# An attention and two-MLP kernel with the order of weight conversions and early loads changed on ScalarE, GpSimd and SyncE

### What is the reference?

```python
# q, k, v: (8, 8, 576, 64); chunks of 64 tokens attend to themselves alone
scores = (1 / sqrt(64)) * matmul(q_c, k_c^T)
attn = exp(scores - max) / (sum + 1e-9)
x = matmul(attn, v_c)                      # as (4608, 512) tokens x model
h = x @ moe_w_in                           # (512, 2048)
x = (relu(h) ** 2) @ moe_w_out             # (2048, 512)
h = x @ moe2_w_in
g = where(h >= 1, h, where(h <= -1, 0, (h + 1) ** 2 / 4))
out = g @ moe2_w_out                       # (4608, 512)
```

### What was edited?

- ScalarE, first tile: the conversion of output-weight slice 1 moves from behind slice 0's hidden values to behind slice 1's relu and squares, ahead of the copies of q and k.
- SyncE: the q and k of the sixth group (number 5) are issued behind the wait for the first relu, no longer ahead of it.
- GpSimd, last tile of the first stage: input weights of step f - 1 (before: f) and then output weights of step f - 2, as on ScalarE; the load of the second pair's sums is issued ahead of the last two slices of output weights.
- ScalarE, start of the second stage: the copy of the first product comes ahead of the conversion of output-weight slice 14.

```diff
@@ sync
             load_early_qk(GROUPS, fifth_qk_loaded, fifth_qk_loaded)
+            sp.wait_ge(relu_done, 1)
             load_qk(5, 1)
-            sp.wait_ge(relu_done, 1)
             load_v(4, 0)
@@ gpsimd
             for f in range(FT + 2):
-                if f < FT:
-                    late_weights_in(f)
+                if 1 <= f <= FT:
+                    late_weights_in(f - 1)
+                if f == FT:
+                    pool.wait_ge(h_ready, FT * TILES)
+                    load_w_sums(1, 1)
                 if f >= 2:
                     late_weights_out(f - 2)
                 if f == 12:
                     pool.wait_ge(h_ready, FT * LAST_A + 12)
                     load_w_sums(0, 0)
-                if f == FT:
-                    pool.wait_ge(h_ready, FT * TILES)
-                    load_w_sums(1, 1)
@@ scalar, tile
+                    if isinstance(t, int) and (t, f) == (0, 1):
+                        weights_out(1)
                     if attends and not past(t, 1) and f == 1:
                         copy_q(GROUPS)
                         copy_k(GROUPS)
...
-                    if isinstance(t, int) and t == 0 and f + 1 < FT:
+                    if isinstance(t, int) and t == 0 and 1 <= f < FT - 1:
                         weights_out(f + 1)
@@ scalar, tile_of_pairs
                     if n == 0:
                         late_weights_in(FT - 1)
-                        late_weights_out(FT - 2)
                         act.wait_ge(w_in_lo, 2 * FT)
                     act.wait_ge(product_ready, NP * n + 1)
                     act.wait_ge(hid_lo, s - 1)
                     nc.scalar.copy(h_sums[:, 0, HALF:], product(0)).then_inc(first_copied, 1)
+                    if n == 0:
+                        late_weights_out(FT - 2)
```

### What did one profiled run look like?

One profiled execution on the slowest core, in us unless ns is written; L12 is line 12 of the kernel. 1 busy time (PEld: TensorE's weight loads), 2 busy tenths in 40 slices (PEclk: granted clock), 3 DMA queues, 4 the chain that ended last, 5 costly groups with the idle time before them and its releaser, 6 DMA issues.

```text
span 1611.5 us, 27732 instructions
## 1 busy us (share of the span) xinstructions
PE 1596.8 (99%) x10590; PEld 1379.6 (86%) x10590; DVE 1097.1 (68%) x2188; ACT 632.0 (39%) x1506; POOL 249.4 (15%) x322
## 2 busy tenths in 40 slices
PE   8999999999999999999999999999999999999999
PEld 6888888888888888888888999999999999999998
DVE  4778776666767766653146777777777777776865
ACT  5554444444344444443553333323233323233322
POOL 5644031120404010000342000000000000000000
PEclk9999999999999999999999999999999999999999
DMA  9534132222313121201335353534353534344341
GB/s 195 134 89 120 34 112 53 73 79 62 104 27 111 40 86 28 65 14 47 108 95 176 100 157 106 157 104 140 97 157 105 157 106 136 100 130 132 105 131 53
DMA packets 174513, 162.20 MB, mean 101 GB/s; under 512 B 117281, under 2 KB 123425, under 8 KB 172081
## 3 DMA queue, kind: packets, MB, share of 16 engines
q0 software_dynamic: 44448, 96.54, 20.2%
q1 hardware_dynamic: 127280, 63.26, 14.6%
q10 hardware_dynamic: 2656, 0.66, 0.2%
HBM read 133.17 MB, written 27.26 MB: 100 GB/s over the span
## 4 chain that ended last, share of the span: by engine, by line
PE 97%; DMA 1%; DVE 1%; POOL 1%; issue 0%; ACT 0%; SPq 0%; DVEq 0%; POOLq 0%
PE banks L695 24%; PE banks L691 24%; PE banks L617 24%; PE banks L664 22%; PE banks L746 1%; PE banks L758 1%; DMA stage<-in_moe_w_out_dram 0%; DMA w_in_split<-w_in_sums_split 0%; DMA shared<-in_k_dram 0%; POOL w_out_split L493 0%; DVE prob_sum L1210 0%; POOL w_in_split L477 0%; DVE score_max L1184 0%; PE banks L734 0%; POOL w_in_split L488 0%
## 5 line engine op out<-in xcount | busy, mean ns | idle before, releaser
L691 PE MATMUL banks<-hidden_split,w_out_split 128*128 128x512 f32 x1728 | 417.9, 391 | 0.0
L617 PE MATMUL banks<-x_t_split,w_in_split 128*128 128x512 f32 x1716 | 409.3, 389 | 0.0
L695 PE MATMUL banks<-w_out_split,hidden_split 128*128 128x512 f32 x1728 | 405.1, 390 | 0.0
L691 PEld LDWEIGHTS banks<-hidden_split,w_out_split 128*128 128x128 f32 x1728 | 322.7, 188 | 67.7 <-issue 0.2
L617 PEld LDWEIGHTS banks<-x_t_split,w_in_split 128*128 128x128 f32 x1716 | 322.0, 188 | 66.8
L695 PEld LDWEIGHTS banks<-w_out_split,hidden_split 128*128 128x128 f32 x1728 | 319.9, 188 | 63.4
L1362 DVE TENSOR_TENSOR hidden_raw<-banks,hidden_raw 128x256 f32<-128x256 f32 x504 | 200.3, 421 | 118.3 <-PE banks L664 105.2
L1290 DVE TENSOR_TENSOR hidden_split<-banks,hidden_split 128x512 fp32r<-128x512 f32 x144 | 99.6, 691 | 212.4 <-ACT banks L996 211.5
L1075 ACT ACTIVATE hidden_relu<-hidden_raw 128x512 f32<-128x512 f32 x144 | 91.0, 632 | 375.4 <-DVE hidden_raw L1362 260.2
L991 ACT ACTIVATE banks<-banks 128x512 f32<-128x512 f32 x144 | 84.6, 588 | 375.9 <-PE banks L617 374.0
L664 PE MATMUL banks<-x_sums_split,w_in_split 128*128 128x256 f32 x1728 | 219.6, 283 | 2.6 <-ACT hidden_raw L1065 2.1
(11 more groups left out here) (95 smaller groups left out, 1009.0 us busy)
## 6 DMA issues: line engine op xcount, KB each, us to landing
w_in_split<-w_in_sums_split POOLq DMA_DIRECT2D x72, 1024.0 KB, 5.5
mlp_out_t<-stage SPq DMA_DIRECT2D x9, 1024.0 KB, 3.9
v_and_probs_t<-mlp_out_t SPq DMA_DIRECT2D x9, 1024.0 KB, 7.3
shared<-in_q_dram SPq DMA_DIRECT2D x68, 128.0 KB, 3.0
shared<-in_k_dram SPq DMA_DIRECT2D x68, 128.0 KB, 3.1
v_and_probs_t<-in_v_dram SPq DMA_DIRECT2D x66, 128.0 KB, 3.1
w_in_sums_split<-stage POOLq DMA_DIRECT2D x16, 512.0 KB, 3.0
out_dram<-stage SPq DMA_DIRECT2D x8, 1024.0 KB, 5.0
```

The lines of the kernel that those rows point to most:

```text
L617: last = nc.tensor.matmul(h_ps[:, bank, :], w_in[:, kt, w, cols], x_t[:, par, x, kt, :], start=(kt == 0 and w == HI and x == HI), stop=(kt ...
L691: last = nc.tensor.matmul(acc[:, j, :], w_out[:, of_w, w, cols], hid[:, half, x, :], start=first, stop=end)
L695: last = nc.tensor.matmul(acc[:, j, :], hid[:, half, w, cols], w_out[:, of_w, x, :], start=first, stop=end)
```

### How long did it take before?

| | us |
|---|---|
| median of 3 runs | 1612.79 (1612.43 to 1614.35) |
| the profiled execution's own time | 1613.41 |
| its span | 1611.5 |
| PE busy | 1596.8 (99%) |
| DVE busy | 1097.1 (68%) |
| ACT busy | 632.0 (39%) |
| POOL busy | 249.4 (15%) |

### What happened to the run time?

New time over old: 0.9973, so close to no change.

| | before | after |
|---|---|---|
| median, us | 1612.79 (1612.38 to 1616.64, 9 runs) | 1609.1 (1608.83 to 1609.49, 9 runs) |
| ratio, 95% interval | | 0.9973 (0.9963 to 0.9984) |
| profiled execution's own time and span, us | 1613.41, 1611.5 | 1608.96, 1607.2 |
| PE busy, us | 1596.8 | 1596.3 |

The kernel became 3.7 us (0.27%) faster by the medians, and 4.3 us by the spans of the two profiled executions, of which the one of the kernel before was 0.6 us above its median. TensorE's busy time is the same within 0.5 us: what went is idle time.

What follows compares the result with a forecast made beforehand. TensorE was taken to bound the kernel, 1596.8 us of matmuls in a 1611.5 us span, with only idle gaps to win. 1.7 + 2.1 = 3.8 us gave 1609.0 us, range 1607.2 to 1611.6 us.

Steps and rivals of the forecast that it cites:

- The gap at the start: Before the first attention scores: relu and squares done during the transfer wait bring q and k copies earlier; 1.7 us gain.
- the later q and k load: At the start: makes room for the output-weight transfer and may bring the gain near the whole 1.92 us idle.
- The gap at the second stage: At the change to the second stage: first product's copy ahead and GpSimd's output weights less behind remove TensorE's gap; 2.1 us.
- The sums of the second pair: Second stage: issued about 4 us earlier, they land in time, but the 1.40 us returns in VectorE's addition wait; counted nothing.
- The way to slower: Sixth q and k land late for VectorE, holding TensorE; earlier sums eat the second gain; near 1615 us; slower 0.05.

### Why was the prediction right in its sum, and where its reasons were off?

The cause of the outcome: two idle gaps of TensorE are gone, one at the start (1.92 us in the profile before) and one at the change to the second stage (2.12 us). The first closes because ScalarE runs the second slice's relu before it waits for output weights; the second because GpSimd handles the late output weights one step sooner, so that their staging buffer is free and the next slice has landed when ScalarE asks for it. A kernel with these two reorderings alone took 1609.41 us, against 1609.1 us for the full change and 1612.79 us before; each alone took 1612.19 and 1610.49 us, against 1613.08 us of the kernel before beside them. SyncE issued the load of that slice at 846.14 us before, and at 840.15 us with GpSimd's order alone changed. TensorE's busy time didn't change (1596.8 and 1596.3 us).

That the sum of 3.8 us came so near the measured 3.7 us is in part luck: by the medians the first term was about 0.6 us too large and the second about 0.5 us too small.

**The gap at the start, forecast at 1.7 us.** Right in mechanism, too large in size. ScalarE's copies of q and k hold up the attention scores on TensorE; they were to come earlier once the second relu no longer stood behind a wait for output weights. In the profiles the scores start 2.07 us earlier, 0.09 us of which was there before this stretch. By the medians it is worth less: 0.9 us with ScalarE's order alone and 1.2 us with the later load of q and k alone, neither separated from nothing by its interval, and 1610.49 - 1609.41 = 1.1 us on top of GpSimd's order. The likely reason is in the other profiles: three kernels whose start is as before show a gap of 0.76, 1.27 and 1.17 us where the profile before has 1.92 us, because ScalarE had its transfer, and began the conversion, at 30.23, 30.52 and 30.30 us instead of 31.11 us (in the first of them slower matmuls ahead also took 0.28 us of the gap). Their scores start at 33.55 to 33.84 us, and those of the kernels with a changed start at 32.31 to 32.80 us. A wait that ends with a transfer was priced from one execution in which it landed later than in the others. And the later q and k load, which the prediction had as a supplement to the reordering, is a second way to the same gain: alone, it lets the transfer land by 28.6 instead of 31.1 us and closes the gap with ScalarE's order unchanged.

**The gap at the second stage, forecast at 2.1 us.** Near in size: 2.3 us in the profiles, 2.6 us by the medians with GpSimd's order alone. The reason was half wrong. The prediction named the copy of the first product ahead of the slice-14 weights first and GpSimd's order second. The copy ahead alone gained nothing in the median, 1614.15 against 1613.08 us (its fastest execution, at a mean clock of 1.0, took 1611.64 us). It removes the 2.12 us gap, but the sums of the second pair are still issued behind slice 14, so TensorE waits for them 3.74 us in one piece (1.40 us before), and in the profile ran at the granted clock of 0.50 after it: 18 matmuls took 4.18 instead of 2.39 us. With the sums ahead as well, the wait was 0.99 us, the clock full, and the kernel took 1611.51 us. With GpSimd's order alone the copy stays where it was and is not late.

**The sums of the second pair, counted as nothing.** Right in value, with one step wrong. The prediction had them land in time, and the time that they save turn up again in the wait for VectorE's addition behind them. TensorE waited 0.68 us for them (1.05 us in a second profile of the same kernel), the transfer taking 6.55 us from issue to release (844.71 to 851.26) instead of 5.65 us (850.72 to 856.37); it was issued 0.6 us behind that of the last output weights, which may be why. That cost nothing, since VectorE's chain releases TensorE shortly after: from the last `down` of the first MLP to the resumption on the addition it is 8.60 us with the sums ahead, 8.59 us with GpSimd's new order and the sums behind, and 8.59 us in the kernel before. With VectorE's two output copies out of that chain and the sums issued one step earlier still, the wait for them went and the next one grew from 0.44 to 1.14 us, at the same total time (1608.34 against 1608.4 us).

**The way to slower**, the sixth q and k landing too late for VectorE, didn't occur: with that load alone moved the kernel took 1611.87 us, 1.2 us less.

**What was left in VectorE's chain.** Moving VectorE's two output copies behind the additions gave 1608.4 us. Its head was a subtraction of 0.68 us that took 1.8 us while GpSimd subtracted the last output weights. Moving GpSimd's subtraction of these weights to a later place gave no more at first (1608.24 us), as it pushed the sums of the third pair back; with these issued ahead of it the kernel took 1607.35 us.

### What carries over to other kernels?

Where a conversion waits for a transfer, look first at what the transfer waited for: the staging buffer was freed one step late by another engine's order, and mending that made two further reorderings superfluous. When one gap before a fixed arrival is closed alone, the next wait grows by it, and may grow long enough to be paid for twice, by the wait and by slow matmuls behind it. Price a wait on a transfer from several executions, not from one.

### What did the runs show of the hardware?

The clock: when TensorE had been idle 3.74 us (until 855.49 us), in the kernel with the copy alone ahead, the granted clock was 0.50 (1.2 GHz) already, and stayed so for 5.5 us of matmuls, to 861 us. After an idle time of 2.11 us at the start of the second stage, in the two kernels with a change at the start alone, it stayed at 1.00 for about the first microsecond of matmuls and was then 0.50 for a little over 3 us, 0.66 on average over 5 us in both, while in the profile before a gap of 2.12 us at the same place was followed by 5 us at 1.00. There the slow matmuls (12 of 128x512 in 3.96 and 3.31 us instead of 2.91 us) cost little, since TensorE no longer had to wait for the second pair's sums behind them: from the end of the gap to the first pair's `down` it is 12.13 and 12.60 us, against 12.35 us before. The Trainium skill, "TensorE: Matmul & The Clock Gate", section "Why this matters for your kernels", asks that idle gaps between bursts of matmuls be kept short, since an idle stretch brings the lower clock back. By that rule the 3.74 us gap costs its slow matmuls, which the trace shows.

VectorE beside GpSimd: the subtraction of two operands in SBUF (128x512) took 1.79 us when GpSimd's subtraction was already under way, and 0.68 us by itself. Where VectorE's began first, it was GpSimd's that took longer: in the kernel with the later q and k load alone VectorE's began at 855.57 us and took 0.69 us, and GpSimd's, from 855.58 us, took 1.83 us, where it takes 1.29 us by itself. An addition with one operand in PSUM that began at 846.50 us, inside GpSimd's subtraction of slice 14 (845.80 to 847.09 us), took 0.42 us as elsewhere. The Trainium skill, "GPSIMD Engine Reference", section "1. Specifications", says that GpSimd's SBUF interfaces are shared with VectorE and contend with VectorE instructions that have two SBUF inputs. The trace agrees with the former; that the PSUM form is wholly free of it was not measured by itself.

```profile
852.03 1.50 POOL L493 TENSOR_TENSOR w_out_split<-stage,w_out_split 128x512 fp32r<-128x512 f32 x1 [4.95 <-ACT w_out_split L911]
852.29 1.79 DVE L1402 TENSOR_TENSOR hidden_split<-hidden_raw,hidden_split 128x512 fp32r<-128x512 f32 x1
...
855.20 0.68 DVE L1402 TENSOR_TENSOR hidden_split<-hidden_raw,hidden_split 128x512 fp32r<-128x512 f32 x1
```

These lines are from the timeline of the full change: the same instruction, with GpSimd's at its side and 2.9 us later without.
